# Due counts, tables, filler matmuls and a pad write in a convolution with two mixtures of experts

### Which function is being tuned?

```python
# x: 4 x 3584 x 192; out = causal convolution of 7 taps, softmax weights per head
x = attn_out.reshape(14336, 192)
# mixture 1: the one expert with the highest logit
expert_idx = np.argmax(x @ w_gate, axis=1)          # 8 experts
for e in range(E):
    mask = expert_idx == e
    out[mask] = gate_w[mask, None] * (np.maximum(x[mask] @ w1[e], 0.0) @ w2[e])   # 192 -> 1024 -> 192
# mixture 2: the two highest of noisy logits, weights a softmax of the two
noisy_logits = x @ w_gate + np.log1p(np.exp(x @ w_noise)) * noise
for e in range(E):
    for k in range(2):
        mask = top2[:, k] == e
        out[mask] += top2_w[mask, k, None] * (np.maximum(x[mask] @ w1[e], 0.0) @ w2[e])
```

### What does the change do?

The counts for the due times are taken at chunks 4 to 10 instead of 4 to 13; the last of them fills the remaining columns. The splits of the first expert's w1 are moved into earlier chunks. VectorE computes the tables of mixture 1 ahead of the first transpose, and the low parts of the second half of the folded gates between that transpose and its split. TensorE runs 20 filler matmuls after the count of mixture 1, and 24, 4 and 22 around the last ranks and the count of mixture 2; they write a PSUM bank that nothing reads then. In mixture 2 the pad write of the next expert is issued after the loads of the next slot instead of ahead of them.

```diff
+WARM_FIRST, WARM_SECOND = 20, (24, 4, 22)
-W1_HIGH_AT, W1_LOW_AT, W2_HIGH_AT = 10, 11, {14: (0, 1)}
+W1_HIGH_AT, W1_LOW_AT, W2_HIGH_AT = {10: (0, 1), 11: (2, 3)}, {11: (0, 1), 12: (2, 3)}, {14: (0, 1)}
...
-EARLY_AT = list(range(4, CHUNKS - 1))
-DUE_COLUMNS = len(EARLY_AT) + 1
+EARLY_AT = list(range(4, CHUNKS - 4))
+DUE_COLUMNS = CHUNKS - EARLY_AT[0]
...
                     start, more = slots_of(sp_, m, e)
-                    if m == 1:
-                        pad(e + 1)
...
                             load_rows(row_of(e, (E - 1) * CAP) + j * SLOT + SLOT)
+                            with sp_.If(j < 1):
+                                pad(e + 1)
+                        with sp_.Else():
+                            with sp_.If(more < 1):
+                                pad(e + 1)
...
-                    V.tensor_copy(first_count[:, :, k], bank[2][0:1, RANKS:RANKS + EARLY_EXPERTS])
                     if c == EARLY_AT[-1]:
-                        link(V.tensor_copy(first_count[:, :, k + 1], bank[2][0:1, RANKS:RANKS + EARLY_EXPERTS]))
+                        link(V.tensor_copy(first_count[:, :, k:], bc(bank[2][0:1, RANKS:RANKS + EARLY_EXPERTS].unsqueeze(2),
+                                                                     [1, EARLY_EXPERTS, DUE_COLUMNS - k])))
+                    else:
+                        V.tensor_copy(first_count[:, :, k], bank[2][0:1, RANKS:RANKS + EARLY_EXPERTS])
...
                     place_first(CHUNKS - 1, last_chunk)
-                    low_gates(1)
-                else:
-                    tables(m)
+                tables(m)
...
                 turn_x(0)
+                if m == 0:
+                    low_gates(1)
                 split_x(0)
...
-                if m == 0:
-                    tables(m)
                 dve.wait_ge(tables_ready[m], 1)
...
+            def keep_busy(b, n):
+
+                for i in range(n):
+                    T.matmul(bank[b][:].rearrange("p (k c) -> p k c", k=4), ones_b[:], bc(ones_b[:].unsqueeze(1), [P, 4, P]),
+                             start=(i == 0), stop=(i == n - 1))
...
                     T.matmul(bank[6][:, 0:E], ones_b[:], count2[:, 0, :], start=True, stop=True).then_inc(counted[m], 1)
+                    keep_busy(0, WARM_SECOND[2])
                 else:
                     T.matmul(bank[6][:, 0:E], ones_b[0:TILE, :], seen[:, :, CHUNK], start=True, stop=True).then_inc(counted[m], 1)
+                    keep_busy(0, WARM_FIRST)
...
                 if m == 0:
+                    keep_busy(0, WARM_SECOND[0])
                     second_ranks(total)
+                    keep_busy(0, WARM_SECOND[1])
```

More of the change, by code:

```diff
@@ L421, in _ @@
                             load_rows(row_of(e, (E - 1) * CAP) + j * SLOT + SLOT)
-                            if m == 0:
-                                with sp_.If(j < 1):
-                                    pad(e + 1)
-                        with sp_.Else():
-                            if m == 0:
-                                with sp_.If(more < 1):
-                                    pad(e + 1)
+                            with sp_.If(j < 1):
[3 more added lines that the diff above has]
+                                pad(e + 1)
+                            if m == 0:
                                 with sp_.If(e < 1):
@@ L577, in _ @@
                     conv_last(c + 2)
-                if W1_HIGH_AT <= c < W1_HIGH_AT + PAIRS:
-                    split_w1_h(0, c - W1_HIGH_AT)
+                for p in W1_HIGH_AT.get(c, ()):
+                    split_w1_h(0, p)
                 if c in FOLD_ACROSS_AT:
@@ L838, in _ @@
                     early_slots()
-                if W1_LOW_AT <= c < W1_LOW_AT + PAIRS:
-                    split_w1_l(0, c - W1_LOW_AT)
+                for p in W1_LOW_AT.get(c, ()):
+                    split_w1_l(0, p)
             last_chunk = link
@@ L1132, in first_ranks @@
                          seen[:, :, 0:CHUNK].rearrange("p e t -> p t e"), start=False, stop=True).then_inc(rank_done, 1)
+            def keep_busy(b, n):
+                for i in range(n):
+                    T.matmul(bank[b][:].rearrange("p (k c) -> p k c", k=4), ones_b[:], bc(ones_b[:].unsqueeze(1), [P, 4, P]),
+                             start=(i == 0), stop=(i == n - 1))
             def warm_up():
                 pe.wait_ge(setup_pool, 1)
-                for i in range(WARM):
-                    T.matmul(bank[7][:].rearrange("p (k c) -> p k c", k=4), ones_b[:], bc(ones_b[:].unsqueeze(1), [P, 4, P]),
-                             start=(i == 0), stop=(i == WARM - 1))
+                keep_busy(7, WARM)
             def fold(e):
```

### Where does the old version spend its time?

One profiled execution on the slowest core, in us unless ns is written; L12 is line 12 of the kernel. 1 busy time (PEld: TensorE's weight loads), 2 busy tenths in 40 slices (PEclk: granted clock), 3 DMA queues, 4 the chain that ended last, 5 costly groups with the idle time before them and its releaser, 6 DMA issues.

```text
span 1894.9 us, 50409 instructions
## 1 busy us (share of the span) xinstructions
PE 1822.2 (96%) x13552; PEld 1764.2 (93%) x13552; DVE 1281.6 (68%) x3619; ACT 874.9 (46%) x1958; POOL 855.6 (45%) x1239
## 2 busy tenths in 40 slices
PE   9978999999999999699999999999999999999997
PEld 6648999999999999699999999999999999999997
DVE  5777888888888888755655655655655656656555
ACT  5554555545555455344443443443443434434343
POOL 4888655554444444433333333333333333333333
PEclk9999999999999999899999999999999999999999
DMA  8745544544444343544444444544544544544443
GB/s 288 224 122 148 132 119 122 135 100 120 112 105 118 93 124 86 137 68 50 77 67 50 80 65 51 93 50 51 93 51 52 93 51 54 90 51 75 70 51 40
DMA packets 503377, 178.02 MB, mean 94 GB/s; under 512 B 441383, under 2 KB 484791, under 8 KB 501047
## 3 DMA queue, kind: packets, MB, share of 16 engines
q1 hardware_dynamic: 452135, 118.55, 30.6%
q0 software_dynamic: 51072, 58.70, 17.2%
q10 hardware_dynamic: 144, 0.49, 0.1%
HBM read 102.10 MB, written 78.07 MB: 95 GB/s over the span
## 4 chain that ended last, share of the span: by engine, by line
PE 82%; DVE 7%; issue 5%; SPq 2%; DVEq 1%; DMA 1%; ACT 1%; POOL 0%; ACTq 0%; POOLq 0%
PE bank L1223 27%; PE bank L1224 12%; PE bank L1204 8%; PE bank L1207 8%; PE bank L1208 8%; PE bank L1206 7%; PE bank L1205 7%; DVE h_l L921 2%; PE bank L1075 2%; PE bank L1151 1%; SPq L363 1%; DMA blocks<-rows_of_mixture 0%; PE bank L1138 0%; DVEq L281 0%; DVE w1hs L719 0%
## 5 line engine op out<-in xcount | busy, mean ns | idle before, releaser
L1223 PE MATMUL bank<-w2hl,h_h 128*128 128x384 f32 (+1 forms) x2832 | 849.3, 364 | 24.8 <-DVE h_l L921 24.2
L1224 PE MATMUL bank<-w2hl,h_l 128*128 128x192 f32 (+1 forms) x2832 | 720.6, 254 | 0.0
L1223 PEld LDWEIGHTS bank<-w2hl,h_h 128*128 128x128 f32 x2832 | 532.4, 188 | 34.1 <-DVE h_l L921 31.2
L613 ACT ACTIVATE h_h<-bank 128x512 fp32r<-128x512 f32 x708 | 422.8, 597 | 295.1 <-PE bank L1208 275.2
L921 DVE SCALAR_TENSOR_TENSOR h_l<-bank,h_h 128x512 fp32r<-128x512 f32 x708 | 484.2, 685 | 110.7 <-ACT h_h L613 57.5
L1371 POOL DMA_INDIRECT out<-y,at_c x232 | 363.0, 1565 | 401.8 <-DVE y L916 347.7
L1224 PEld LDWEIGHTS bank<-w2hl,h_l 128*128 128x128 f32 x2832 | 541.2, 191 | 0.0
L1204 PE MATMUL bank<-x_hl,w1hs 128*128 128x256 f32 x1416 | 405.8, 287 | 16.6 <-DVE x_hl L894 16.2
L1207 PE MATMUL bank<-x_hl,w1hs 128*128 128x256 f32 x1416 | 403.1, 285 | 0.0
L1206 PE MATMUL bank<-x_hl,w1hs 128*128 128x256 f32 x1416 | 400.9, 283 | 0.0
L1208 PE MATMUL bank<-x_hl,w1hs 128*128 128x256 f32 x1416 | 400.7, 283 | 0.0
(11 more groups left out here) (197 smaller groups left out, 1466.5 us busy)
## 6 DMA issues: line engine op xcount, KB each, us to landing
blocks<-rows_of_mixture SPq DMA_DIRECT2D x716, 64.0 KB
raw<-in_w_of_both SPq DMA_DIRECT2D x18, 1024.0 KB, 5.4
raw<-in_w_of_both SPq DMA_DIRECT2D x18, 768.0 KB
out<-zeros SPq DMA_DIRECT2D x62, 192.0 KB, 9.5
x_in<-in_x SPq DMA_DIRECT2D x15, 768.0 KB, 6.2
raw<-in_moe_w_turned SPq DMA_DIRECT2D x8, 768.0 KB
rows_of_mixture<-pad_rows SPq DMA_DIRECT2D x22, 208.0 KB, 2.1
rows_of_mixture<-x_in,pos POOLq DMA_INDIRECT x248
```

The source lines that it names most:

```text
L613: nc.scalar.activation(h_h[:, 2 * p:2 * p + 2, :].rearrange("p c t -> p (c t)"), bank[1 + p][:], ACT.Relu).then_inc(hh_ready[m], 1)
L1223: T.matmul(dst, h_h[:, c, tok], both, start=(c == 0), stop=False)
L1224: last = T.matmul(bank[5 + a][:, 0:width], h_l[:, c, tok], w2hl[:, c, 0:width], start=False, stop=(c == F // P - 1))
```

### What were the times without the change?

| what | value |
|---|---|
| median of 3 runs | 1895.11 us (1893.85 to 1896.73) |
| the profiled execution's own time | 1896.63 us |
| its span in the trace | 1894.9 us |
| TensorE busy | 1822.2 us (96%) |
| VectorE busy | 1281.6 us (68%) |
| share of TensorE in the chain that ended last | 82% |
| marks that a chunk's rows have landed (15) | first at 44.1 us, last at 215.4 us |

### What did the forecast say?

The prediction took TensorE, 96% busy, to bound both mixtures, with the change acting only where it waits: 1895.1 us less 4.5 at the start and 1.5 between the mixtures gave 1889.1; predicted 1889 us, between 1884.5 and 1894.5.

### Faster or slower?

Run time went up by 2.3%.

The changed kernel took 1938.13 us (median of 4 runs, 1936.6 to 1940.08) against 1894.57 us before: ratio 1.0229, 95% interval 1.0216 to 1.0242, so it is slower by 43.6 us. The profiled execution's span grew from 1894.9 to 1937.2 us.

The account below looks back on a forecast made before the run.

Parts of the forecast that it names:

- the strongest way to the other side: Mixture 1: slots due past the eleventh chunk wait for all fifteen, until 215.4 us; about 1898 us, chance of slower 0.08.
- The loads pace the first turns and move up by about 5 us: Start of mixture 1: tables ready near 140 instead of 145.37 us, loads about 5 us earlier; 4.5 us together with fillers.
- the forecast gain: Whole kernel: 4.5 us at the start and 1.5 us between the mixtures, taken from 1895.1 us.
- Fillers give back 2 us at the start and 2.3 us between: Before each mixture's first layer 1: fillers raise TensorE's half clock, some 2 us and 2.3 us; the second capped at 1.5.
- 1.5 us between the mixtures: Between the mixtures: pad write behind the loads brings the next blocks 1.5 us forward, so about 1.5 us is kept.

### Why was the prediction wrong?

The main cause of the outcome is the due count of one slot. The counts now end with the one taken at the eleventh chunk, which holds the rows of ten. Expert 0 has 957 rows after ten chunks and 1,067 after eleven, and its fourth slot needs 1,024, so that slot is due after all fifteen chunks instead of eleven. SyncE's load for the fourth turn moved from 172.31 to 215.19 us, right behind the last landed mark at 213.72 us, for which SyncE waited 48.7 us, and VectorE and TensorE idled 49 us for it. The shorter due counts put alone into the kernel before gave 1938.88 us against 1894.62; the whole change with the counts taken up to one chunk later gave 1894.44 us.

The prediction was 1889 us, between 1884.5 and 1894.5; measured were 1938.13 us. Point by point:

- *The shorter due counts: nothing in the sum, and as the strongest way to the other side a slot due past the eleventh chunk and needed near 200 us, about 1898 us.* This is the step that failed. The mechanism was named, and the slot and the price were wrong: the first slot that it caught was needed at about 167 us, not 200, so the wait was 48.7 us and the loss 43.6, instead of some 10. The prediction did not count the rows. The 960 rows of a chunk split evenly over 8 experts are 120, which would fill 1,024 in the ninth chunk; expert 0 gets fewer. With three slots of expert 0 at the front instead of four, the slot caught was expert 1's fifth, in the eighth turn, and the changed kernel took 1896.33 us: there the forecast price was about right.
- *The loads pace the first turns and move up by about 5 us, since the tables are ready earlier.* The tables were ready 5.4 us earlier, as forecast, and the second and third load moved up by 5.5 and 5.9 us. But a load of the first turns has a second condition, the chunk mark, which I took to be met; it moves only up to the later of the two. Even in the whole change with counts up to chunk 11 the fourth load waits for the eleventh mark (168.99 us, load at 170.46), which left 1.9 us of the lead, and at the eighth load it was gone (213.41 against 213.29 us); why the last 1.9 us went is open. With three slots of expert 0 at the front as well, no load of the first turns waited for a mark and a lead of some 4 us was kept to the ninth turn. That kernel took 1890.52 us against 1896.56, close to the size of the forecast gain; three slots alone gave nothing (1896.16 us).
- *Fillers give back 2 us at the start and 2.3 us between.* They raise the granted clock (from 0.50 to 1.00 between the mixtures). At the start the twenty took 7.34 us, not the 6 that were guessed, and ended at 143.45 us, 1.1 us after the operand was ready; the first layer 1 began 0.4 us later than before and took 4.94 us instead of 6.82, so 1.5 us were won there. Between the mixtures TensorE afterwards waits for the next blocks by way of VectorE, and the prediction did cap the gain there by the blocks, at 1.5 us. In the time nothing of it shows: with the counts up to chunk 11 the whole change took 1894.44 us with fillers and 1893.65 without.
- *1.5 us between the mixtures.* VectorE's mark behind the last turn of mixture 1 moved from 780.6 to 824.9 us, 44.3 us, and the span grew by 42.3, so the rest of the changed kernel is 2.0 us shorter, 1112.3 instead of 1114.3 us. Single traces differ by about as much: the rest takes 1112.8, 1112.8 and 1113.3 us in the three other kernels with fillers and the moved pad write, 1113.3 in the one with the moved pad write and no fillers, and 1113.8 in the two others with neither. So the term lies between 0.5 and 2.0 us, about the size forecast. The next turn's blocks, as VectorE's transpose shows them, follow its mark by 17.4 to 18.0 us in the five kernels with the moved pad write (17.6 in the one without fillers) and by 18.8 to 19.1 in the three without: the pad's place brings them 0.8 to 1.7 us forward, as forecast, and it does so without fillers. The pad write was not moved alone in any run.

In the changed kernel SyncE issued nothing between 162.83 and 215.19 us, so no later load passed the one that waited. The Trainium skill, page "DMA: Bandwidth & Descriptors", section "Anatomy of one DMA — SWDGE (gpsimd) path", says that a DMA engine does not wait on semaphores and that the issuing sequencer does the waiting; the trace agrees: the 48.7 us of waiting stand on SyncE's queue, ahead of the load that it then issues.

### What carries over to other kernels?

Before a condition is made coarser, look up in the data where each user of it stands, not at the average: here 67 rows decided over 43 us. When the thing that paces a stage is made faster, list what else each step waits for and how much slack it has, since a lead can be no larger than that slack. Here the fourth load stood 5.05 us behind the eleventh mark before the change; a load that waits goes 1.47 us behind its mark, and in the changed kernel with counts up to chunk 11 the mark itself came 1.73 us later, so 1.85 us of lead were left. A raised clock is worth only what the next wait does not take back.

### What did the runs show of the hardware?

The twenty fillers at the start began at a granted clock of 0.50 and took 7.34 us, over which it was 0.60 in the mean; the 22 that began at full clock took 4.91 us. That is 0.37 and 0.22 us each. The Trainium skill, page "TensorE: Matmul & The Clock Gate", section "Wait — 56ns, not 53.3ns?", gives 426.7 ns for a matmul of 512 columns at 1.2 GHz and 215.7 ns at 2.4 GHz; the trace agrees, since its twenty lie between and the 22 close to the second value.

```profile
829.25 4.91 PE L1135 MATMUL bank<-ones_b 128*128 128x512 bf16 x22
```

Fillers that begin at half clock keep TensorE for longer than their number at full clock says, and here they ran past the arrival of the operand that they were to bridge. Not expected either was how fixed the distance from a mark to the load that waits for it is: 1.47 or 1.48 us in five kernels. A load at that distance most likely waited for the mark; the distance alone does not prove it, as a load can stand close behind a mark by chance (1.26 us in the kernel with three slots and counts up to chunk 11, where SyncE's queue has no wait for a mark). The view of that queue's own waits settles it.
